# All TensorE transpositions read rows, identity and PSUM target as fp32r

### Which function is being tuned?

```python
scores = scale * np.matmul(q, k.transpose(0, 1, 3, 2))      # batch 4, 8 heads, 576 tokens, head 64
attn = exp(masked scores - max) ; attn /= attn.sum(-1) + 1e-9
x = (attn @ v).transpose(0, 2, 1, 3).reshape(2304, 512)
noisy = x @ w_gate + np.log1p(np.exp(x @ w_noise)) * noise   # 8 experts
top2, top2_w = the two largest of noisy, and their softmax
for e in range(8):                                           # F = 1024
    h = np.maximum(x[mask] @ w1[e], 0.0)
    out[mask] += top2_w[mask, k, None] * (h @ w2[e])
g = out @ moe2_w_gate                                        # F2 = 1536
result = (g / (1 + np.exp(-g)) * (out @ moe2_w_val)) @ moe2_w_out
```

### What was edited?

The bytes of the two arenas that hold the rows (`arena` and `rest`) get second names of type fp32r at the same addresses. All five kinds of transposition read their rows by these names, write PSUM by an fp32r view, and take their identity from a copy of type fp32r, `ident_r`, that VectorE makes once in the second attention step behind a wait for the constants; TensorE waits for it before its first transposition. The engines that write the rows and those that read the transposed blocks out of PSUM use the fp32 names as before.

```diff
--- before.py
+++ after.py
@@ -94,6 +94,7 @@
 
         cbf = sb("cbf", [P, CB], BF16)
         cfs = sb("cfs", [P, KF])
+        ident_r = sb("ident_r", [P, P], F32R)
         wgate = sb("wgate", [P, DC, 16])
 
         wts = sb("wts", [P, ROOM + 2 * 2 * EW], F32R)
@@ -123,7 +124,13 @@
         early = ExitStack()
         arena = early.enter_context(nc.sbuf_tensor("arena", [P, ARENA], F32))
         early.close()
+        raw = ExitStack()
+        arena_r = raw.enter_context(nc.sbuf_tensor("arena_r", [P, ARENA], F32R))
+        raw.close()
         REST = GB * ROW + 4 * GN + GT * D + 2 * D
+        raw = ExitStack()
+        rest_r = raw.enter_context(nc.sbuf_tensor("rest_r", [P, REST], F32R))
+        raw.close()
         rest = sb("rest", [P, REST])
 
         xin = sb("xin", [P, 2, DC, GN], F32R)
@@ -151,6 +158,8 @@
         q_sb = [part(PAIRS * QT).rearrange("p (a i) -> p a i", a=PAIRS) for _ in range(2)]
         k_sb = [part(PAIRS * P).rearrange("p (a i) -> p a i", a=PAIRS) for _ in range(2)]
         v_sb = [part(HEADS * VW).rearrange("p (h d) -> p h d", h=HEADS) for _ in range(VB)]
+        probs_r = [arena_r[0:QT, at[0] + u * HEADS * P:at[0] + (u + 1) * HEADS * P].rearrange("p (s k) -> p s k", s=HEADS)
+                   for u in range(2)]
         probs = [part(HEADS * P, QT).rearrange("p (s k) -> p s k", s=HEADS) for _ in range(2)]
         probsT = part(HEADS * QT).rearrange("p (s i) -> p s i", s=HEADS)
         x_at = at[0]
@@ -163,6 +172,7 @@
         lp = part(TT * 16).rearrange("p (i e) -> p i e", i=TT)
         ld = part(TT * 16).rearrange("p (i e) -> p i e", i=TT)
         zeros = part(D)
+        x_r = [arena_r[0:QT, x_at + c * ROW + 16:x_at + c * ROW + 16 + D] for c in range(XB)]
         x_logits = [arena[0:QT, x_at + c * ROW:x_at + c * ROW + 2 * (ROW - 16)]
                     .rearrange("p (k r) -> p k r", k=2)[:, :, 0:16] for c in range(XB)]
         masks = part(TPB * PAIRS * P // 2, QT).bitcast(BF16)
@@ -178,7 +188,9 @@
 
         at[0] = 0
         gath = [later(ROW) for _ in range(GB)]
+        xg_r = rest_r[:, at[0]:at[0] + D]
         xg = later(D)
+        h_r = rest_r[:, at[0]:at[0] + F]
         h_sb = later(F)
         y_sb = later(D)
         assert at[0] <= REST, at[0]
@@ -186,6 +198,7 @@
 
         pairs = [gath[0][:, 0:D], gath[1][:, 0:D], gath[2][:, 0:D], gath[3][:, 0:D], later(D), later(D)]
         ya, yb = pairs[0:GT], pairs[GT:2 * GT]
+        ya_r = [rest_r[:, k * ROW:k * ROW + D] for k in range(GT)]
         out_late = [later(D) for _ in range(GT - 1)]
         assert at[0] <= REST, at[0]
         at[0] = GB * ROW
@@ -221,6 +234,7 @@
         mask_in = sem("mask_in")
         const_in = sem("const_in")
         r_const = sem("r_const")
+        eye_copied = sem("eye_copied")
         qk_in = [sem(f"qk_in{i}") for i in range(2)]
         v_in = [sem(f"v_in{i}") for i in range(VB)]
         z_made = sem("z_made")
@@ -423,14 +437,15 @@
                                 mm.then_inc(scores, 1)
                 if isinstance(t, int) and t == 1:
                     pe.wait_ge(const_in, 32)
+                    pe.wait_ge(eye_copied, 1)
                 def turn_probs(s):
                     if exists(t - 1):
                         pe.wait_ge(expd, 2 * t - 1 + s)
                         if exists(t - 2):
                             pe.wait_ge(p_copied, 2 * t - 3 + s)
                         for a in range(PAIRS):
-                            mm = pe.transpose(ps_pt[:, s, a * QT:(a + 1) * QT], probs[1 - u][:, PAIRS * s + a, :],
-                                              ident[0:QT, 0:QT])
+                            mm = pe.transpose(ps_pt[:, s, a * QT:(a + 1) * QT].bitcast(F32R), probs_r[1 - u][:, PAIRS * s + a, :],
+                                              ident_r[0:QT, 0:QT])
                         mm.then_inc(p_turned, 1)
 
                 turn_probs(0)
@@ -439,8 +454,8 @@
                     if exists(t - 3):
                         pe.wait_ge(x_copied, t - 2)
                     for i in range(DC):
-                        mm = pe.transpose(ps_xt[:, i * QT:(i + 1) * QT], x_sb[(c - 2) % XB][:, 16 + i * P:16 + (i + 1) * P],
-                                          ident[0:QT, 0:QT])
+                        mm = pe.transpose(ps_xt[:, i * QT:(i + 1) * QT].bitcast(F32R), x_r[(c - 2) % XB][:, i * P:(i + 1) * P],
+                                          ident_r[0:QT, 0:QT])
                     mm.then_inc(x_turned, 1)
                 turn_probs(1)
                 if exists(t - 1):
@@ -496,16 +511,16 @@
                 return wts[:, bass.ds(a, 512)]
 
             def turn_x(t, first=False):
-                rows = xg
+                rows = xg_r
                 if first:
 
-                    rows = gath[0][:, 16:16 + D]
+                    rows = rest_r[:, 16:16 + D]
                     pe.wait_ge(g_in[0], 16)
                 else:
                     pe.wait_ge(xg_in, 16 * t)
                     pe.wait_ge(m_xlo, t)
                 for c in range(DC):
-                    mm = pe.transpose(ps_x[:, c * P:(c + 1) * P], rows[:, c * P:(c + 1) * P], ident)
+                    mm = pe.transpose(ps_x[:, c * P:(c + 1) * P].bitcast(F32R), rows[:, c * P:(c + 1) * P], ident_r[:])
                     if first and c == 0:
 
                         mm.then_inc(m_y, 1)
@@ -542,8 +557,8 @@
                 if not first:
                     pe.wait_ge(m_hlo, 2 * t - 1 + half)
                 for c in range(4):
-                    mm = pe.transpose(ps_ht[:, half, c * P:(c + 1) * P],
-                                      h_sb[:, (4 * half + c) * P:(4 * half + c + 1) * P], ident)
+                    mm = pe.transpose(ps_ht[:, half, c * P:(c + 1) * P].bitcast(F32R),
+                                      h_r[:, (4 * half + c) * P:(4 * half + c + 1) * P], ident_r[:])
                 mm.then_inc(m_hturned, 1)
 
             def expert_step(t, last=False):
@@ -578,7 +593,7 @@
                 if k and not (isinstance(n, int) and n == 0):
                     pe.wait_ge(f_h, FB * n - 1)
                 for c in range(DC):
-                    mm = pe.transpose(ps_x2[k][:, c * P:(c + 1) * P], ya[k][:, c * P:(c + 1) * P], ident)
+                    mm = pe.transpose(ps_x2[k][:, c * P:(c + 1) * P].bitcast(F32R), ya_r[k][:, c * P:(c + 1) * P], ident_r[:])
                 mm.then_inc(f_xturned, 1)
 
             def gate_val(n, m, s):
@@ -644,6 +659,9 @@
         def _(dve):
             def step(j, u, j3, c):
                 t = 2 * j + u
+                if isinstance(t, int) and t == 1:
+                    dve.wait_ge(const_in, 32)
+                    nc.vector.tensor_copy(ident_r[:], ident).then_inc(eye_copied, 1)
                 if exists(t):
                     for s in range(2):
                         dve.wait_ge(scores, 2 * t + s + 1)
```

### What did one profiled run look like?

One profiled execution on the slowest core, in us unless ns is written; L12 is line 12 of the kernel. 1 busy time (PEld: TensorE's weight loads), 2 busy tenths in 40 slices (PEclk: granted clock), 3 DMA queues, 4 the chain that ended last, 5 costly groups with the idle time before them and its releaser, 6 DMA issues.

```text
span 1172.9 us, 19457 instructions
## 1 busy us (share of the span) xinstructions
PE 1120.0 (95%) x6316; PEld 979.7 (84%) x6317; DVE 410.6 (35%) x699; ACT 290.5 (25%) x651; POOL 484.5 (41%) x334
## 2 busy tenths in 40 slices
PE   7999259999999999999999998999999999999998
PEld 6899248888888888888888878999999999999997
DVE  5688542222222222222222234432332422423222
ACT  5788201211211211111111113221121211211211
POOL 6776054188957657483968229510010100100000
PEclk9899669999999999999999999999999999999999
DMA  8898358567533434242534223220020010200000
GB/s 273 261 287 280 101 165 261 172 211 244 180 116 92 132 96 126 86 134 65 157 100 137 89 72 99 73 81 1 1 81 0 19 61 0 80 0 0 27 1 27
DMA packets 61869, 128.74 MB, mean 110 GB/s; under 512 B 12272, under 2 KB 20464, under 8 KB 61840
## 3 DMA queue, kind: packets, MB, share of 16 engines
q0 software_dynamic: 18128, 64.42, 18.4%
q1 hardware_dynamic: 31472, 41.65, 10.7%
q10 hardware_dynamic: 12240, 22.29, 5.8%
HBM read 94.21 MB, written 34.11 MB: 109 GB/s over the span
## 4 chain that ended last, share of the span: by engine, by line
PE 93%; DVE 2%; DMA 2%; ACT 1%; POOL 1%; issue 1%; SPq 0%; ACTq 0%; DVEq 0%; POOLq 0%
PE bank L491 14%; PE bank L493 14%; PE bank L492 14%; PE bank L598 4%; PE bank L600 4%; PE bank L599 4%; PE wide L600 4%; PE wide L598 4%; PE wide L599 4%; PE wide L545 3%; PE wide L616 3%; PE wide L453 3%; PE wide L618 3%; PE wide L617 3%; PE bank L420 2%; PE bank L508 2%
## 5 line engine op out<-in xcount | busy, mean ns | idle before, releaser
L1018 POOL TENSOR_TENSOR wts<-stage,cfs 128x1024 fp32r<-128x1024 f32 x82 | 156.3, 1906 | 140.3 <-PE bank L493 130.0
L1020 POOL TENSOR_TENSOR wts<-stage,wts 128x1024 fp32r<-128x1024 f32 x82 | 196.7, 2399 | 6.4
L787 DVE TENSOR_TENSOR hid<-wide,hid 128x512 fp32r<-128x512 f32 x86 | 59.5, 692 | 266.2 <-ACT hid L919 266.2
L491 PE MATMUL bank<-wts,xin 128*128 x344 | 140.3, 408 | 2.9 <-DVE xin L781 2.9
L491 PE MATMUL bank<-wts,hid 128*128 x344 | 139.5, 406 | 0.4 <-issue 0.4
L919 ACT CAST hid<-wide 128x512 fp32r<-128x512 f32 x86 | 50.5, 587 | 348.0 <-PE wide L545 324.0
L1104 POOL DMA_INDIRECT rest<-ysort,posi x36 | 34.4, 955 | 247.5 <-PE bank L581 237.8
L493 PE MATMUL bank<-wts,xin 128*128 x344 | 136.6, 397 | 0.0
L492 PE MATMUL bank<-wts,xin 128*128 x344 | 136.5, 397 | 0.0
L493 PE MATMUL bank<-wts,hid 128*128 x344 | 135.9, 395 | 0.0
L492 PE MATMUL bank<-wts,hid 128*128 x344 | 135.8, 395 | 0.0
(11 more groups left out here) (122 smaller groups left out, 1884.3 us busy)
## 6 DMA issues: line engine op xcount, KB each, us to landing
stage<-wexp POOLq DMA_DIRECT2D x64, 512.0 KB, 4.1
xsort<-rest SPq DMA_DIRECT2D x43, 256.0 KB, 3.2
ysort<-rest ACTq DMA_DIRECT2D x43, 256.0 KB, 2.1
rest<-xsort ACTq DMA_DIRECT2D x42, 256.0 KB, 2.9
stage<-wffn POOLq DMA_DIRECT2D x18, 512.0 KB, 3.9
arena<-vt SPq DMA_DIRECT2D x24, 260.0 KB, 4.3
arena<-kt SPq DMA_DIRECT2D x24, 256.0 KB, 3.4
arena<-qt SPq DMA_DIRECT2D x24, 192.0 KB, 4.6
```

Of the source, the lines that this page charges most:

```text
L491: pe.matmul(dst, lhs[:, 0, c, :], w_hi_at, start=first, stop=False)
L787: nc.vector.tensor_tensor(hT[:, 1, cs, :], wide[0][:, half, :].rearrange("p (c i) -> p c i", c=4), hT[:, 0, cs, :].bitcast(F32), ALU.subtr ...
L1018: nc.gpsimd.tensor_tensor(hi, stage[u][:], cvec(K_ONE, 1).to_broadcast([P, CH]), ALU.mult).then_inc(w_hi, 1)
L1020: nc.gpsimd.tensor_tensor(lo, stage[u][:], hi.bitcast(F32), ALU.subtract).then_inc(w_lo, 1)
```

### How long did it take before?

| what | before |
|---|---|
| time, median of 3 runs | 1172.07 us (1171.41 to 1173.06) |
| the profiled execution, its own time | 1174.69 us |
| the profiled execution, its span | 1172.9 us |
| PE busy, share of the span | 1120.0 us, 95% |
| PEld busy | 979.7 us, 84% |
| POOL busy | 484.5 us, 41% |
| DVE busy | 410.6 us, 35% |
| ACT busy | 290.5 us, 25% |
| PE in the stretch 30 to 120 us (attention) | 86.97 of 90 us |
| PE in the stretch 120 to 160 us (routing) | 8.33 of 40 us |
| PE in the stretch 200 to 800 us (experts, then the last stage) | 596.30 of 600 us |
| PE in the stretch 860 to 1172 us (last stage) | 308.60 of 312 us |

### What was expected?

TensorE was taken to bound the kernel wherever the change acts: 588 transpositions in experts and last stage save 27 ns each, 16 us, and attention 2 to 3 us, giving 1153 us, range 1134 to 1173 us.

### Faster or slower?

Change in run time: +4.8%.

The changed kernel took 1228.78 us, the median of four runs (1227.66 to 1230.05), against 1172.57 us for the kernel before (median of four, 1171.41 to 1174.11): a ratio of 1.0476, with a 95% interval from 1.0453 to 1.0499. The change made the kernel slower by 56 us, where a gain of some 19 us was forecast. One of four later runs of the same kernel took 1162.81 us and the others 1226.80 to 1229.17 us; the last experiment is about them.

The account below looks back on a forecast made before the run.

Parts of the forecast that it names:

- a gain of some 19 us: Whole kernel: 16 us from experts and last stage, 2 to 3 us from attention; chance 0.70 of over 0.2% faster.
- a gain of 2 to 3 us: Attention: only the first of three groups of transpositions counts, some 0.1 us in each of 24 tiles.
- The way to a slower kernel that was named: All 588 transpositions: fp32r weight loads of 190 ns against 140, exposed, add 29 us, 1201 us; chance of slower 0.10.
- The mechanism forecast for the experts: Experts, TensorE-bound: each of 43 x 12 transpositions falls from 110 to some 83 ns, shortening the stage by as much.
- where 2 us were forecast: Last stage: 72 transpositions save 27 ns each.
- where some 0.1 us was forecast: Attention, each of 24 tiles: gain from the first transposition group; the multiplication by v waits for ScalarE's copies.

Follow-up runs that it names:

- the last experiment: The changed kernel run four more times, unchanged: 1226.80, 1227.79, 1229.17 and 1162.81 us; the kernel before took 1171.62 us.

### Why was the prediction wrong?

The main cause, shown: with fp32r transpositions attention no longer brings TensorE's clock up, in seven of eight runs. In the trace it runs at 1.2 GHz from end to end, its tiles take 7.42 us instead of 4.44, and the experts begin at 220.5 us instead of 158.7. With the attention transpositions alone put back to fp32 the kernel took 1163.49 us (0.9928 of the kernel before, 0.9904 to 0.9952); with them as fp32r and one burst of six wide fp32 matmuls early in attention, 1170.02 us, with the clock up from the end of the burst at 24.76 us to the last tiles of that stage.

- *The step that failed*: the forecast of 1153 us took each stage at the pace that the kernel before shows in it, and counted attention as a gain of 2 to 3 us. It had no term for the clock, although the chain before shows attention at both levels: sixteen score matmuls take 1.96 us at 42.68 us, where the granted clock is 0.50, and 1.05 us later. The measured term is +61.8 us up to the start of the experts.
- *The way to a slower kernel that was named* was another one: fp32r weight loads of 190 ns in place of 140, exposed between short matmuls, 29 us over all stages. The weight loads of the transpositions of h are still 140 ns. Only the first matmul behind each group pays, 0.30 us instead of 0.23; why it does stays open.
- *The mechanism forecast for the experts was right, its size was not*: a transposition was to take 83 ns, from 110, and the stage to shorten by as much. Four of them and the matmul behind them went from 0.44 + 0.23 = 0.67 us to 0.29 + 0.30 = 0.59 us, and eight with theirs from 1.11 to 0.94 us. Per transposition that is about 20 ns less, not 27. The experts gained 8.9 us instead of 14 (516 times 27 ns). The last stage gained nothing that shows (477.3 us from the last transposition of h to the end, and 477.2 before), where 2 us were forecast.
- *In attention at the full clock the change is worth almost nothing*: a tile takes 4.41 us with fp32r transpositions and the clock up, 4.44 before, where some 0.1 us was forecast.

What is it about these transpositions? That fp32r as such, or going back and forth between it and fp32, bars the upper level is refuted by two runs in which the clock is up among fp32r transpositions: the one with the burst, and the changed kernel with narrow fp32 matmuls added to three early tiles and three wide ones to each tile of the loop, which had the low lengths up to 50 us and the scores at 1.05 us from its first wide set on (1218.83 and 1220.09 us, with the added work). That short matmuls are enough to lose the clock without any fp32r is shown by the kernel before with 24 narrow instructions added per tile: it took 1295.74 us, with granted clocks of 0.50 to 0.76 from 30 us to the end of attention, while TensorE's records filled 209.93 of 210 us up to 240 us. So the clock rose among added matmuls of 384 columns, and fell behind added ones of 16. Why fp32r transpositions lose it stays open, little as they differ: four of attention's take 0.51 us in the chain at the low level, where plain fp32 ones take 0.64, and 0.34 against 0.33 at the upper. No run changed their length or their number alone, or those of the probabilities and of x apart.

From 60 to 100 us the changed kernel's TensorE is busy for 40.00 of 40 us by the records, at the low level, so being busy by the records is not enough for the upper one. The Trainium skill, page "TensorE: Matmul & The Clock Gate", section "Why this matters for your kernels", advises keeping TensorE continuously busy to get the full clock; here the measurement differs. Section "Part 4: PE-mode transpose" of the same page of the Trainium skill says that the full clock does not engage for transposes. The trace agrees as far as the stage with fp32r ones stays at the low level; with fp32 ones the clock rises in the same stage, and no run shows what part the transpositions have in that.

The stage of the changed kernel that shows this (us, busy us and instructions of PE, PEld, DVE, ACT and POOL, granted clock, DMA share, GB/s; the 1.00 tells nothing here, since the matmuls have their 1.2 GHz lengths):

```profile
60.00:100.00 40.00, 40.00 (x283) 38.12 (x283) 19.20 (x38) 19.71 (x62) 15.31 (x10) 1.00 0.55 167
```

The start decides, and not always alike: of eight runs of the changed kernel seven took 1226.8 to 1230.1 us and one 1162.81 us. A steady tile with fp32r transpositions holds the upper level but did not reach it from the lower one in 160 us; the start, where score and value matmuls follow each other without the gate matmuls, seems to reach it now and then. The run with wide matmuls in every tile, which has the changed kernel's program up to its first wide one, had the rise at 18.3 us, before it. In the start TensorE also waits for ScalarE's copy before the first multiplication by v (12.76 to 13.41 us), which it does not in the kernel before; but the run that rose at 18.3 us has that wait too (12.93 to 13.57). Why one start does and another does not stays open.

### What carries over to other kernels?

Before shortening matmuls in a stage of small ones, look whether that stage has TensorE at both clock levels in the profile: if it has, the stage may be near the edge, and making its matmuls cheaper can cost more than they take. Judge the level by the length of a group that the change does not touch, here 1.05 or 1.96 us for sixteen score matmuls. Put the cheaper form where long matmuls surround it, and test each stage apart: with fp32r transpositions in the experts and the last stage alone the kernel took 1163.49 us, 0.7% less than before, of which the last stage shows nothing (477.5 us from the last transposition of h to the end, and 477.2 before). And run the kernel several times: here one run in eight would have shown a gain.

### What was not expected of the hardware?

- A TensorE that is busy without a gap by its records, 160.00 of 160 us from 20 to 180 us, ran at 1.2 GHz all that time.
- The same program of attention ran at 2.4 GHz from 25 to some 120 us behind a burst of 7.28 us, and at 1.2 GHz for the whole stage without it: either level, once there, held for at least 95 us.
- The granted clock of the profile reads 1.00 before the first recorded change, also while matmuls take their 1.2 GHz lengths: 1.96 us for sixteen scores at a reading of 1.00 after, and at 0.50 before.
- An fp32r transposition of 128 x 128 costs some 90 ns between long matmuls (0.71 us for eight, 0.36 us for four, after taking 0.23 us off for the matmul behind them), with the same weight load of 140 ns as the fp32 one at 110 ns.
